# Splitting the next unit's weight preparation in three parts, ordered by product, between the sums of a Strassen-like matmul

### What does this kernel compute?

```python
x = attention(q, k, v, s)           # 4 batches, 8 heads, 576 positions, 64 wide; causal, with a decay bias
# first MLP: 2304 tokens, 512 -> 1536 (gate and value) -> 512
rms = np.sqrt(np.mean(x * x, axis=-1, keepdims=True) + 1e-06)
xn = x / rms * rms_g
g = xn @ w_gate
silu = g * (1.0 / (1.0 + np.exp(-g)))
val = xn @ w_val
x = (silu * val @ w_out).astype(np.float32)
# second MLP: 512 -> 2048 -> 512
h = x @ w_in
g = h - np.tanh(h)
return (g @ w_out).astype(np.float32)
```

### What was edited?

The seven weight blocks of the next unit are prepared in three parts (2, 3 and 2 blocks) in place of two (4 and 3). The blocks' places in ST and WU are permuted so that the products use them in about the order of the parts. ScalarE writes the first two parts right after `p1`, ahead of the unit's activations, and no longer waits for all four sums. VectorE places each part behind a sum. The load of a unit's weights becomes two DMAs of 256 KB. In the last unit of a phase the first down steps' operands take the places of the parts, and the pieces of the next block's normalisation are spread differently.

```diff
-PRODUCTS = [(3, 0, 0, True), (0, 5, 1, True), (1, 3, 2, True), (2, 4, 3, True),
-            (4, 1, 0, False), (6, 2, 2, False), (5, 6, 3, False)]
+PRODUCTS = [(1, 0, 0, True), (0, 5, 1, True), (3, 3, 2, True), (4, 4, 3, True),
+            (2, 1, 0, False), (6, 2, 2, False), (5, 6, 3, False)]
+PARTS = [slice(0, 2), slice(2, 5), slice(5, 7)]
+PART_OF = [0, 0, 1, 1, 1, 2, 2]
 EARLY = 4
-MS_UNIT, RINV_UNIT, NORM_UNIT = 5, 6, M1 - 2
+MS_UNIT = 5
+RINVS = {6: (0, 1), 7: (2, 3), 8: (4, 5), 9: (6,), 10: (7,)}
...
# SyncE, load_unit
-                    sp.wait_ge(wu_lo, 2 * (u - 2))
-                sp.dma_start(ST[:, u % 2, 3:7], w_up[row]).then_inc(raw_in[u % 2], 16)
+                    sp.wait_ge(wu_lo, 3 * (u - 2))
+                for at, half in ((1, 0), (5, 1)):
+                    sp.dma_start(ST[:, u % 2, at:at + 2], w_up[row, :, half * 4 * P:(half + 1) * 4 * P]
+                                 ).then_inc(raw_in[u % 2], 16)
...
# ScalarE, weights_hi
-                cols = slice(0, EARLY) if part == 0 else slice(EARLY, 7)
-                act.wait_ge(s_done, 4 * (u + 1))
+                cols = PARTS[part]
+                act.wait_ge(s_done, 4 * u + part + 2)
...
# ScalarE, the units
+                    p1(u)
                     if i < end:
                         weights_hi(u + 1, 0)
-                    else:
-                        deep_hi(mlp, sc, 0)
-                    p1(u)
+                        weights_hi(u + 1, 1)
+                    else:
+                        deep_hi_w(mlp, sc, 0)
+                        deep_hi_h(mlp, sc, 0)
                     if mlp:
                         activate(mlp, sc, i, 0)
-                    if i < end:
-                        weights_hi(u + 1, 1)
-                    else:
-                        deep_hi(mlp, sc, 1)
                     if mlp == 0 and sc + 1 < NSC and i == MS_UNIT:
                         root_wide(sc + 1)
-                    for n in range(*((1, 4) if mlp else (0, 2))):
+                    activate(mlp, sc, i, mlp)
+                    if i < end:
+                        weights_hi(u + 1, 2)
+                    else:
+                        deep_hi_w(mlp, sc, 1)
+                    for n in range(mlp + 1, 2 + 2 * mlp):
                         activate(mlp, sc, i, n)
+                    if i == end:
+                        deep_hi_h(mlp, sc, 1)
...
# VectorE, the units
+                    combine(u, 0)
                     if i < end:
                         weights_lo(u + 1, 0)
                     else:
-                        deep_lo(mlp, sc, 0)
-                    for n in range(3):
-                        combine(u, n)
+                        deep_lo_w(mlp, sc, 0)
+                    combine(u, 1)
+                    combine(u, 2)
                     if i < end:
                         weights_lo(u + 1, 1)
                     else:
-                        deep_lo(mlp, sc, 1)
+                        deep_lo_h(mlp, sc, 0)
+                    combine(u, 3)
+                    combine(u, 4)
                     if mlp:
                         first_gate(sc, i)
-                    for n in range(3, 5):
-                        combine(u, n)
+                    if i < end:
+                        weights_lo(u + 1, 2)
+                    else:
+                        deep_lo_w(mlp, sc, 1)
+                        deep_lo_h(mlp, sc, 1)
```

More of the change, by code:

```diff
@@ L268, in load_unit @@
                 if u == 2:
-                    sp.wait_ge(wu0_lo, 2)
+                    sp.wait_ge(wu0_lo, 3)
                 elif u > 2:
-                    sp.wait_ge(wu_lo, 2 * (u - 2))
-                sp.dma_start(ST[:, u % 2, 3:7], w_up[row]).then_inc(raw_in[u % 2], 16)
+                    sp.wait_ge(wu_lo, 3 * (u - 2))
+                for at, half in ((1, 0), (5, 1)):
+                    sp.dma_start(ST[:, u % 2, at:at + 2], w_up[row, :, half * 4 * P:(half + 1) * 4 * P]
+                                 ).then_inc(raw_in[u % 2], 16)
             def load_deep(mlp, sc, k):
@@ L384, in sums @@
                 raw = ST[:, u % 2]
-                pool.wait_ge(raw_in[u % 2], 16 * (u // 2 + 1))
-                pool.tensor_tensor(raw[:, 1], raw[:, 6], raw[:, 5], ALU.add).then_inc(s_done, 1)
+                pool.wait_ge(raw_in[u % 2], 2 * 16 * (u // 2 + 1))
+                pool.tensor_tensor(raw[:, 3], raw[:, 6], raw[:, 5], ALU.add).then_inc(s_done, 1)
                 pool.wait_ge(s_done, 4 * u + 1)
-                pool.tensor_tensor(raw[:, 0], raw[:, 1], raw[:, 3], ALU.subtract).then_inc(s_done, 1)
-                pool.tensor_tensor(raw[:, 2], raw[:, 3], raw[:, 6], ALU.subtract).then_inc(s_done, 1)
+                pool.tensor_tensor(raw[:, 0], raw[:, 3], raw[:, 1], ALU.subtract).then_inc(s_done, 1)
+                pool.tensor_tensor(raw[:, 4], raw[:, 1], raw[:, 6], ALU.subtract).then_inc(s_done, 1)
                 pool.wait_ge(s_done, 4 * u + 3)
-                pool.tensor_tensor(raw[:, 6], raw[:, 4], raw[:, 0], ALU.subtract).then_inc(s_done, 1)
+                pool.tensor_tensor(raw[:, 6], raw[:, 2], raw[:, 0], ALU.subtract).then_inc(s_done, 1)
             def first_weights(part):
-                cols = slice(0, EARLY) if part == 0 else slice(EARLY, 7)
+                cols = PARTS[part]
                 pool.wait_ge(s_done, 4)
@@ L446, in extra @@
                         first_weights(1)
+                        first_weights(2)
                     if p == 3:
@@ L649, in root_wide, with deep_hi_w @@
                                    ).then_inc(rmsw_done, 1)
-            def deep_hi(mlp, sc, k):
+            def deep_hi_w(mlp, sc, k):
                 d = deep(mlp, sc, k)
@@ L659, in deep_hi, with deep_hi_h @@
                 act.activation(WD[:, d % 2, 0], WR[:, d % 2], ACT.Copy).then_inc(d_hi, 1)
+            def deep_hi_h(mlp, sc, k):
+                d = deep(mlp, sc, k)
+                if k >= 2:
+                    act.wait_ge(d_mm, d - 1 - PHASES.index((mlp, sc)))
+                elif d >= 2:
+                    act.wait_ge(y_mm, outs(mlp, sc))
                 i = k if mlp == 0 else k // 2
@@ L708, in _ @@
                     if k + 2 < DEPTH[mlp]:
-                        deep_hi(mlp, sc, k + 2)
+                        deep_hi_w(mlp, sc, k + 2)
+                        deep_hi_h(mlp, sc, k + 2)
                     if x + 1 < len(PHASES):
@@ L713, in _ @@
                         if WU_AT <= k < WU_AT + 1:
-                            for part in range(2):
+                            for part in range(3):
                                 weights_hi(u + 1 + k - WU_AT, part)
@@ L837, in weights_lo @@
             def weights_lo(u, part):
-                cols = slice(0, EARLY) if part == 0 else slice(EARLY, 7)
-                dve.wait_ge(wu_hi, 2 * (u - 1) + part + 1)
+                cols = PARTS[part]
+                dve.wait_ge(wu_hi, 3 * (u - 1) + part + 1)
                 dve.tensor_tensor(WU[u % 2][:, 1, cols], ST[:, u % 2, cols], WU[u % 2][:, 0, cols].bitcast(F32),
@@ L883, in norm_wide, with deep_lo_w @@
                 dve.scalar_tensor_tensor(x, x, gcol[:, t:t + 1], SW[:, 0], ALU.mult, ALU.mult).then_inc(xnw_done, 1)
-            def deep_lo(mlp, sc, k):
+            def deep_lo_w(mlp, sc, k):
                 d = deep(mlp, sc, k)
@@ L890, in deep_lo, with deep_lo_h @@
                                   ).then_inc(d_lo, 1)
+            def deep_lo_h(mlp, sc, k):
+                d = deep(mlp, sc, k)
                 dve.wait_ge(d_hi, 2 * d + 2)
@@ L933, in _ @@
                             add_wide(sc + 1, i)
[L934 to L938, removed]
+                        for n in RINVS.get(i, ()):
+                            rinv_wide(sc + 1, n)
+                        if i == end:
+                            norm_wide(sc + 1, 0)
                 for k in range(DEPTH[mlp]):
                     if k + 2 < DEPTH[mlp]:
-                        deep_lo(mlp, sc, k + 2)
-                    if ahead and k < 2:
-                        norm_wide(sc + 1, k + 2)
+                        deep_lo_w(mlp, sc, k + 2)
+                        deep_lo_h(mlp, sc, k + 2)
+                    if ahead and k < 3:
+                        norm_wide(sc + 1, k + 1)
                     if x + 1 < len(PHASES):
@@ L1063, in products @@
                     if u == 0:
-                        pe.wait_ge(wu0_lo, 1 if a < EARLY else 2)
+                        pe.wait_ge(wu0_lo, PART_OF[a] + 1)
                     else:
-                        pe.wait_ge(wu_lo, 2 * (u - 1) + (1 if a < EARLY else 2))
+                        pe.wait_ge(wu_lo, 3 * (u - 1) + PART_OF[a] + 1)
                     if i == 0:
```

### Where does the old version spend its time?

How to read it: one execution, slowest core, us unless ns; L and a number is a source line. 1 busy time by engine, 2 the same in 40 slices (tenths; PEclk the granted TensorE clock), 3 DMA queues, 4 the chain that set the end, 5 groups by cost and what they waited for, 6 DMA issues and landing times.

```text
span 1093.1 us, 17791 instructions
## 1 busy us (share of the span) xinstructions
PE 1018.1 (93%) x6084; PEld 916.9 (84%) x6084; DVE 740.4 (68%) x1458; ACT 540.4 (49%) x1102; POOL 609.0 (56%) x578
## 2 busy tenths in 40 slices
PE   5999789999999999999999999889998889998998
PEld 4776566778999999999999999877888778887787
DVE  6777677776787668786666746665656656566533
ACT  5777576774543455434534445444444444444433
POOL 7975667973885238872298822773208742087200
PEclk9999989999999999999999999999999999999999
DMA  8443332311212212222212211112232122231122
GB/s 261 132 134 122 88 117 83 130 43 59 78 58 69 68 58 78 61 75 58 77 61 76 78 58 58 58 58 60 67 97 86 58 58 68 88 96 39 39 68 87
DMA packets 39457, 87.73 MB, mean 80 GB/s; under 512 B 4206, under 2 KB 13422, under 8 KB 39370
## 3 DMA queue, kind: packets, MB, share of 16 engines
q1 hardware_dynamic: 39370, 86.60, 25.7%
HBM read 77.28 MB, written 4.87 MB: 75 GB/s over the span
## 4 chain that ended last, share of the span: by engine, by line
PE 61%; DVE 12%; issue 8%; ACT 3%; POOL 2%; DMA 1%; DVEq 0%; SPq 0%; ACTq 0%
PE BK L1041 19%; PE BK L1043 18%; PE BK L1042 18%; PE OP L1010 2%; DVE U L859 2%; PE TP L994 2%; DVE HS L892 2%; ACT WU L603 2%; DVE T L859 1%; PE SC L979 1%; DVE PR L749 1%; DVE V L859 1%; POOL HF L507 1%; DVE X L782 1%; DMA ST<-in_w_up 1%
## 5 line engine op out<-in xcount | busy, mean ns | idle before, releaser
L1041 PE MATMUL BK<-XC,WU 128*128 128x384 f32 x840 | 287.6, 342 | 33.4 <-DVE T L859 26.4
L1043 PE MATMUL BK<-XC,WU 128*128 128x384 f32 x840 | 283.0, 337 | 0.0
L1042 PE MATMUL BK<-XC,WU 128*128 128x384 f32 x840 | 282.9, 337 | 0.0
L841 DVE TENSOR_TENSOR WU<-ST,WU 128x1024 fp32r<-128x1024 f32 x118 | 160.4, 1363 | 67.5 <-ACT WU L603 67.5
L1041 PEld LDWEIGHTS BK<-XC,WU 128*128 128x128 f32 x840 | 158.0, 188 | 47.5 <-issue 47.0
L889 DVE TENSOR_TENSOR WD<-WR,WD 128x512 fp32r<-128x512 f32 x84 | 68.3, 813 | 139.4 <-ACT WD L659 139.3
L1042 PEld LDWEIGHTS BK<-XC,WU 128*128 128x128 f32 x840 | 158.2, 188 | 0.3
L1043 PEld LDWEIGHTS BK<-XC,WU 128*128 128x128 f32 x840 | 158.0, 188 | 0.0
L386 POOL TENSOR_TENSOR ST<-ST 128x256 f32<-128x256 f32 x60 | 72.3, 1206 | 135.5 <-DMA ST<-in_w_up 134.3
L659 ACT ACTIVATE WD<-WR 128x512 fp32r<-128x512 f32 x84 | 52.9, 630 | 168.7 <-PE BK L1043 168.7
L1041 PE MATMUL BK<-WD,HS 128*128 128x512 f32 x288 | 112.3, 390 | 0.7 <-DVE HS L892 0.7
(11 more groups left out here) (110 smaller groups left out, 1996.1 us busy)
## 6 DMA issues: line engine op xcount, KB each, us to landing
ST<-in_w_up SPq DMA_DIRECT2D x60, 512.0 KB, 3.5
WR<-in_w_down SPq DMA_DIRECT2D x84, 256.0 KB, 2.7
Kraw<-in_kT SPq DMA_DIRECT2D x16, 576.0 KB, 4.1
Qraw<-in_qT SPq DMA_DIRECT2D x16, 576.0 KB, 5.9
out_rows<-HF SPq DMA_DIRECT2D x18, 256.0 KB, 2.1
QO<-QA SPq DMA_DIRECT2D x15, 288.0 KB, 6.5
Vt<-in_v SPq DMA_DIRECT2D x16, 256.0 KB, 3.1
Vt<-in_v SPq DMA_DIRECT2D x16, 32.0 KB, 2.0
```

Of the source, the lines that this page charges most:

```text
L841: dve.tensor_tensor(WU[u % 2][:, 1, cols], ST[:, u % 2, cols], WU[u % 2][:, 0, cols].bitcast(F32), ALU.subtract).then_inc(wu_lo, 1)
L1041: pe.matmul(dst, w(0), x(0), start=start, stop=False, skip_group_check=skip_group_check)
L1042: pe.matmul(dst, w(0), x(1), start=False, stop=False, skip_group_check=skip_group_check)
L1043: return pe.matmul(dst, w(1), x(0), start=False, stop=stop, skip_group_check=skip_group_check)
```

### How fast was the old version?

| | before |
|---|---|
| median of 3 runs | 1095.2 us (1094.26 to 1097.35) |
| the profiled execution's own time | 1094.88 us |
| its span | 1093.1 us |
| TensorE matmul busy | 1018.1 us (93%) |
| VectorE busy | 740.4 us (68%) |
| ScalarE busy | 540.4 us (49%) |
| GpSimd busy | 609.0 us (56%) |
| mean granted clock | 0.992 |

### What happened to the run time?

Change in run time: -3.8%.

The changed kernel takes 1053.7 us (median of 4 runs, 1052.3 to 1055.79), the kernel before in the same comparison 1094.87 us. The ratio is 0.9621, with a 95% interval of 0.9599 to 0.9644: 41 us less. The forecast time was 1058 us, in a range of 1049 to 1072.

What follows compares the result with a forecast made beforehand. The prediction took TensorE to set the pace in the first MLP and a loop of handoffs in the second. From 1095 us it took 34 (about 41 at most, less 7) and 3: about 1058 us, range 1049 to 1072.

Steps and rivals of the forecast that it cites:

- The second MLP's units are bound by the handoffs, not by TensorE: Second MLP: 195 matmuls in 42 us, 0.215 us each against 0.174 in the first; a loop of handoffs sets the unit.
- The change cuts the loop and TensorE sets the pace again: Second MLP: units fall from 9.3 to 7.3 us, 2.0 us in 7 unit steps of 3 phases, about 41 us at most.
- about 6.5 us: VectorE's work per unit of the second MLP, counted as under TensorE's 7.3 us.
- The path of the loop: Second MLP: third sum, Tanh, second high parts, low parts, gate, two sums, two Tanhs, 1.04 us weight write, then next copy.
- 7 us off for small stalls and for the second down step's operands: Second MLP: deducted since VectorE would be nearly 90% busy and those operands now come after the last sum.
- 3 us from the first MLP: First MLP: units already near TensorE's pace, giving back perhaps 3 us.
- Three cuts: Copy behind no weight write, first two high parts behind no Tanh, first sums behind no four-block low part; no separate sizes.
- The way to the other side: VectorE and GpSimd slow each other: 0.8 us more in the first MLP's 36 units, near 1120 us; slower given 0.03.

### Why was the prediction right?

The main cause of the 41 us: in the second MLP's units, ScalarE and VectorE handed work to each other in a closed loop of 9.3 us, while TensorE needs 7.35 us for its 42 matmuls. Links of it in one unit of the kernel before (start, length, engine, line):

```profile
852.80 1.04 ACT L603 ACTIVATE WU<-ST 128x1024 fp32r<-128x1024 f32 x1
853.88 1.57 DVE L841 TENSOR_TENSOR WU<-ST,WU 128x1024 fp32r<-128x1024 f32 x1 [1.54 <-ACT WU L603]
855.37 0.54 DVE L859 TENSOR_TENSOR U<-U,BK 128x384 f32<-128x384 f32 x1
...
857.71 0.83 ACT L603 ACTIVATE WU<-ST 128x768 fp32r<-128x768 f32 x1
...
860.06 0.55 DVE L866 TENSOR_TENSOR HF<-BK,HF 128x384 f32<-128x384 f32 x1
...
861.69 0.53 ACT L633 ACTIVATE HF<-U 128x384 f32<-128x384 f32 x1
```

ScalarE writes the high parts of four weight blocks (852.80), VectorE makes their low parts (853.88) and then three sums (from 855.37), ScalarE does the Tanh of the third sum (857.27) and only then writes the other three high parts (857.71), VectorE makes their low parts (858.57), the gate (860.06) and the last two sums, and after the last Tanh (861.69) ScalarE begins the next unit's write at 862.12: once around in 9.32 us. TensorE stood idle in it for 0.4 to 0.5 us until ScalarE's copy of the first product was made and for 1.1 us until the second sum was. With nothing but that one weight write moved ahead of that one Tanh, the kernel took 1063.8 us, 31 us less. With the two engines' orders of the change in every unit and the weights still in two parts it took 1054.5 us, and with everything 1053.7 us, in both cases with steps of 7.35 to 7.44 us on average. The mean granted clock was 0.992 before and after, so the clock has no part in it.

Point by point:

- **The second MLP's units are bound by the handoffs, not by TensorE, although the page calls TensorE 93% busy: right.** It was read from the number of matmuls (0.215 us each there, 0.174 in the first MLP) and from the 9.3 us between two copies of a first product. After the change it is 0.174 us in both. The first MLP was the control that the profile already held: there that weight write stands behind no activation, and in its third block, which has no normalisation between its units, the steps were 7.3 to 7.5 us before and 7.3 to 7.4 after.
- **The change cuts the loop and TensorE sets the pace again, worth at most 41 us over 21 steps from unit to unit: right.** The steps took 194.4 us and then 154.3, which is 40.0 us. For VectorE "about 6.5 us" of work per unit were counted from 28.5 us over 4.6 units, which is 6.2; 35.0 us in 40, or 6.4 per step of 7.35, were measured. The step of the argument, less than TensorE's 7.3, holds with any of the three.
- **The path of the loop: right but for one link.** The prediction closed it by the weight write "and only then the copy of the next unit's first product". The copy ended at 854.22, while VectorE was at the four-block low part until 855.4 and could not begin the first sum before. So this low part and not the copy was on the path; the prediction had it among the cuts, without a place in the loop.
- **7 us off for small stalls and for the second down step's operands: the mis-sized term.** No matmul of the second MLP waits for a sum any more, and the only wait left is 0.7 us for a down step's operand, which was there before. The stalls did not come, since the sixth product, which needs the second sum, starts 0.4 to 1.3 us after it in the 24 units (at 828.57, for instance, with the sum done at 827.76). The steps gave 40.0 us where 34 had been counted. These 6 us are more than the distance from 1058 to 1053.7 us; the rest of them went into the first MLP's smaller gain and the losses ahead of the first unit and at the end.
- **3 us from the first MLP: 1.9 us in the trace.** These were more than lost ahead of the first unit, where the first copy came 2.2 us later. The three profiled kernels with the weights in three parts had this copy at 253.0 to 255.1 us, the five with two parts at 250.8 to 252.3. On average that is 2.4 us more ahead of the first unit, in single profiles; what in the change costs it was not tried. In the first MLP the two engines' orders alone, with the weights in two parts, gave more than the whole change: 421.5 us from its first copy to that of the second MLP, where it had been 425.4. That is 3.9 us, and the split, its DMAs or the new spread of the normalisation gave half of it back.
- **Three cuts were named as if all were needed: only partly so.** The copy ahead of the weight writes, the high parts ahead of the Tanh and the sums ahead of a four-block low part were told as one thing. The high part ahead of the Tanh alone gives 31 us, VectorE's order alone 15 us (1079.9), the three-part split with the new order of the phases' last units 15 us (1080.6). With ScalarE's old order put back in the changed kernel 34 us stay (1060.0), though VectorE waits 1.39 us per unit for the late write again. Each of them shortens the same loop, and the sum is capped by TensorE's pace. The split adds nothing measurable to the two orders: ratios of 0.9632 (0.9615 to 0.9648) without it and 0.9621 (0.9599 to 0.9644) with it.
- **The way to the other side, VectorE and GpSimd slowing each other until the sums are late: not reached.** This way had been priced at 0.8 us more in each of the first MLP's 36 units, "near 1120 us"; that is 29 us, so 1124. It is nearer than the busy shares of the whole span say. In the window inside the second MLP's units GpSimd is now busy 38.9 of 40 us, where it was 29.2 of 42 (over the whole of the same up part 51.6 of 58, where it was 47.3 of 65), while over the whole span it shows 58% after 56%. With the one write moved it was 39.1 of 40 already, and no matmul waited for it.

### What carries over to other kernels?

When engines with fixed instruction orders hand work back and forth, add the durations along the closed path, stage by stage, and compare the sum with what the busiest engine needs for the same unit: the difference is what reordering can give, and cuts of the same loop do not add up beyond it. Look first for an instruction that needs nothing of the current unit (a write for the next one) behind an instruction that waits for its late results; moving that one ahead gave three quarters of the gain here, without splitting anything. The first or last unit of a phase can have an order of its own, and here it cost some 5 us (1060.0 against 1054.5) to leave the last one as it was. And a busy share does not show such a loop: TensorE was listed as busy for 36 of 42 us in it, and the two engines that made it for 28.5 and 18.4.

### What did the runs show of the hardware?

VectorE's and GpSimd's operations on two SBUF tensors take turns. In the kernel before, VectorE's low part of three blocks took 0.96 us where it started 0.08 us ahead of a GpSimd sum (0.95 us is what it takes alone), and the sum took 1.47 us in place of 0.74 (start, length, engine, line):

```profile
968.84 0.96 DVE L841 TENSOR_TENSOR WU<-ST,WU 128x768 fp32r<-128x768 f32 x1 [1.33 <-ACT WU L603]
...
968.10 0.74 POOL L389 TENSOR_TENSOR ST<-ST 128x256 f32<-128x256 f32 x1
968.92 1.47 POOL L391 TENSOR_TENSOR ST<-ST 128x256 f32<-128x256 f32 x1
```

It took 1.69 us in the changed kernel, where a GpSimd gate had started 0.14 us ahead of it:

```profile
828.27 1.69 DVE L861 TENSOR_TENSOR WU<-ST,WU 128x768 fp32r<-128x768 f32 x1
...
828.13 1.01 POOL L513 TENSOR_TENSOR HF<-U,HF 128x384 f32<-128x384 f32 x1
829.11 1.45 POOL L391 TENSOR_TENSOR ST<-ST 128x256 f32<-128x256 f32 x1
830.63 0.74 POOL L393 TENSOR_TENSOR ST<-ST 128x256 f32<-128x256 f32 x1
```

GpSimd's gate ends at 829.14, VectorE's operation 0.82 us after it at 829.96, and GpSimd's next sum 0.60 us after that at 830.56; a sum that meets nothing takes 0.74 (830.63). So the one that starts second ends roughly its own length after the end of the first: this holds for all 46 such low parts of three blocks in the kernel before that met a GpSimd operation under way (0.81 to 0.89 us after its end), and for all 67 sums that met a low part (0.59 to 0.61 us). The Trainium skill ("SBUF — State Buffer", section "Who interferes with whom") says that a `tensor_tensor` with both inputs in SBUF contends with GpSimd's reads, and that the second one waits until the first is through; the trace agrees, with 1.69 us for VectorE as the second and 0.96 us as the first. So part of GpSimd's 38.9 busy us in 40 is waiting for VectorE: a unit has four sums and three gates, which take 6.0 us alone (4 x 0.74 + 3 x 1.01), and 38.9 in 40 us is 7.1 us per step of 7.35. The two engines' busy times in such a stretch are not independent loads that can be added to other stretches.
